# Turning the decays of a gated attention kernel on TensorE instead of VectorE

### Which function is being tuned?

```python
def _attn_ref(q, k, v, alpha):
    for t in range(S):
        state = alpha[:, :, t, :, None] * state + np.einsum('bhd,bhe->bhde', k[:, :, t], v[:, :, t])
        y[:, :, t] = np.einsum('bhd,bhde->bhe', q[:, :, t], state)

def _moe_ref(x, w_in, conv_w, w_out):          # d_model 384, d_ff 1024
    h = np.maximum(x @ w_in, 0.0)
    conv_out = ...                             # 3 taps along the tokens, per channel
    gate = 1.0 / (1.0 + np.exp(-conv_out))
    return h * gate @ w_out

def _moe2_ref(x, g_ln, w_ch1, w_ch2):          # d_ff 1536
    xn = (x - mu) / np.sqrt(var + 1e-06) * g_ln
    return x + np.maximum(xn @ w_ch1, 0.0) @ w_ch2
```

### What does the change do?

Alpha of the 18 later chunks is now loaded by tokens, in two parts per head (dimensions 0 to 31 and 16 to 47, so that it has the layout in which VectorE's block transpose leaves q and k), and is turned by four TensorE transposes into bank 0. This happens right behind the state update of the chunk two before it. VectorE scans it out of PSUM there, one chunk earlier than before. The row statistics of a window (`stat`) move from ahead of the third chunk's scores and mask to behind them, and the four reciprocals of a chunk (`inv`) stand together behind the scores of the chunk before it.

```diff
-            if f == LAG + 5:
+            if f == LAG + 7:
                 mlp += [("stat", j) for j in range(TPW)]
...
-        beside = {("cx", CT - 1): [("sc", A), ("kt", A)],
-                  ("z", 0): [("a", Bc)],
-                  ("z", 1): [("out", A), ("upd", A)],
-                  ("z", 2): [("x", A), ("inv", (Bc, 0)), ("inv", (Bc, 1))],
-                  ("proj2", 0): [("inv", (Bc, 2)), ("inv", (Bc, 3))],
-                  ("z", 3): [("qk", Bc)],
-                  ("proj2", 1): [("a", Cc)],
-                  ("proj2", 2): [("sc", Bc), ("kt", Bc)],
-                  ("z", 5): [("inv", (Cc, 0))],
-                  ("proj2", 3): [("out", Bc), ("upd", Bc)],
-                  ("z", 6): [("x", Bc), ("inv", (Cc, 1)), ("inv", (Cc, 2))],
-                  ("proj2", 4): [("inv", (Cc, 3))],
-                  ("z", 7): [("qk", Cc)],
-                  ("proj2", 5): [("a", An)],
-                  ("proj2", 6): [("sc", Cc), ("kt", Cc)],
-                  ("z", 9): [("inv", (An, 0))],
-                  ("proj2", 7): [("out", Cc), ("upd", Cc)],
-                  ("z", 10): [("x", Cc), ("inv", (An, 1)), ("inv", (An, 2))],
-                  ("proj2", 8): [("inv", (An, 3))],
+        def inverses(n):
+            return [("inv", (n, i)) for i in range(NI)]
+
+        beside = {("cx", CT - 1): [("sc", A), ("kt", A)] + inverses(Bc),
+                  ("turn", CT - 1): [("out", A), ("upd", A), ("a", Cc), ("x", A)],
+                  ("z", 2): [("qk", Bc)],
+                  ("proj2", 2): [("sc", Bc), ("kt", Bc)] + inverses(Cc),
+                  ("proj2", 3): [("out", Bc), ("upd", Bc), ("a", An), ("x", Bc)],
+                  ("z", 6): [("qk", Cc)],
+                  ("proj2", 6): [("sc", Cc), ("kt", Cc)] + inverses(An),
+                  ("proj2", 7): [("out", Cc), ("upd", Cc), ("a", An + 1), ("x", Cc)],
                   ("z", 11): [("qk", An)]}
...
-                    sp.wait_ge(a_turned, EARLY)
-                    sp.wait_ge(a_split, n - EARLY)
-                    by_fours(a_in, alpha, n, a_late)
+                    sp.wait_ge(a_turned, n)
+                    u = n % NCH
+                    for i in range(2):
+                        to = a_in[:, 0:HB].rearrange("s (h e) -> s h e", h=H)[:, :, i * Q:(i + 1) * Q]
+                        of = alpha[n // NCH:n // NCH + 1, :, u * P:(u + 1) * P, i * Q // 2:i * Q // 2 + Q].rearrange("b h s d -> s (b h) d")
+                        sp.dma_start(to, of).then_inc(a_late, 16)
...
-                        if n < EARLY:
-                            dve.wait_ge(a_turned, n + 1)
-                            steps = banks(n)[0]
-                        else:
-                            dve.wait_ge(a_late, 16 * NQ * (n - EARLY + 1))
-                            nc.vector.transpose(by_blocks(decay[n % 2]), blocks(a_in)).then_inc(a_split, 1)
-                            dve.wait_ge(a_split, n - EARLY + 1)
-                            steps = decay[n % 2]
+                        dve.wait_ge(a_turned, n + 1)
+                        steps = banks(n)[0]
...
             def a(g, n):
+                before = same_banks_before(n)
                 if n >= EARLY:
-                    return
-                pe.wait_ge(a_loaded[a_slot(n)], 16 * ([a_slot(u) for u in range(n + 1)].count(a_slot(n))))
-                before = same_banks_before(n)
-                if before >= 0:
+                    pe.wait_ge(a_late, 32 * (n - EARLY + 1))
+                    pe.wait_ge(decay_done, n)
+                    pe.wait_ge(krow_copied, updates_before(n - 1))
+                else:
+                    pe.wait_ge(a_loaded[a_slot(n)], 16 * ([a_slot(u) for u in range(n + 1)].count(a_slot(n))))
+                if 0 <= before < EARLY - 1:
...
                     if n >= EARLY:
-                        pe.wait_ge(decay_done, EARLY)
+                        pe.wait_ge(decay_done, min(n + 2, NCHUNK))
                         pe.wait_ge(krow_copied, updates_before(n))
```

More of the change, by code:

```diff
@@ L140, in window @@
                 mlp.append(("z", f))
-            if f == LAG + 5:
+            if f == LAG + 7:
                 mlp += [("stat", j) for j in range(TPW)]
         mlp += [("res", j) for j in range(TPW)]
-        beside = {("cx", CT - 1): [("sc", A), ("kt", A)],
-                  ("z", 0): [("a", Bc)],
-                  ("z", 1): [("out", A), ("upd", A)],
-                  ("z", 2): [("x", A), ("inv", (Bc, 0)), ("inv", (Bc, 1))],
-                  ("proj2", 0): [("inv", (Bc, 2)), ("inv", (Bc, 3))],
-                  ("z", 3): [("qk", Bc)],
-                  ("proj2", 1): [("a", Cc)],
-                  ("proj2", 2): [("sc", Bc), ("kt", Bc)],
-                  ("z", 5): [("inv", (Cc, 0))],
-                  ("proj2", 3): [("out", Bc), ("upd", Bc)],
-                  ("z", 6): [("x", Bc), ("inv", (Cc, 1)), ("inv", (Cc, 2))],
-                  ("proj2", 4): [("inv", (Cc, 3))],
-                  ("z", 7): [("qk", Cc)],
-                  ("proj2", 5): [("a", An)],
-                  ("proj2", 6): [("sc", Cc), ("kt", Cc)],
-                  ("z", 9): [("inv", (An, 0))],
-                  ("proj2", 7): [("out", Cc), ("upd", Cc)],
-                  ("z", 10): [("x", Cc), ("inv", (An, 1)), ("inv", (An, 2))],
-                  ("proj2", 8): [("inv", (An, 3))],
+        def inverses(n):
[8 more added lines that the diff above has]
+                  ("proj2", 7): [("out", Cc), ("upd", Cc), ("a", An + 1), ("x", Cc)],
                   ("z", 11): [("qk", An)]}
+        if Bc < EARLY:
+            beside["cx", CT - 1].insert(2, ("a", Bc))
         plan = []
@@ L287, in gated_attention_conv_mlp_kernel @@
         k_late = sem("k_late")
-        a_split = sem("a_split")
         q_split = sem("q_split")
@@ L440, in _ @@
             load_keys(AHEAD + 2)
+            load_decays(EARLY)
             for n in range(AHEAD + 2, NCHUNK):
-                if n + 1 < NCHUNK:
-                    load_decays(n + 1)
                 load_values(n)
+                if n + 2 < NCHUNK:
+                    load_decays(n + 2)
                 if n % (NCH // NW) == (AHEAD + 2) % (NCH // NW):
```

### What did one profiled run look like?

One profiled execution on the slowest core, in us unless ns is written; L12 is line 12 of the kernel. 1 busy time (PEld: TensorE's weight loads), 2 busy tenths in 40 slices (PEclk: granted clock), 3 DMA queues, 4 the chain that ended last, 5 costly groups with the idle time before them and its releaser, 6 DMA issues.

```text
span 691.7 us, 12888 instructions
## 1 busy us (share of the span) xinstructions
PE 642.3 (93%) x5141; PEld 610.0 (88%) x5141; DVE 520.8 (75%) x952; ACT 233.3 (34%) x470; POOL 83.2 (12%) x109
## 2 busy tenths in 40 slices
PE   6999899899998999899998999989999999999997
PEld 5888799899898998799987998979988898899897
DVE  6888876787986977779777879668798697438613
ACT  2566342254221531134312442215422253115310
POOL 2574311200001000100001000010000000000000
PEclk9999999999999999999999999999999999999999
DMA  8943035220352014330243203512044300100020
GB/s 188 260 115 91 23 75 139 65 81 1 73 145 84 10 36 104 82 91 1 51 99 82 80 1 69 126 45 72 7 93 120 84 9 17 31 1 34 2 34 34
DMA packets 123237, 47.65 MB, mean 69 GB/s; under 512 B 86799, under 2 KB 122410, under 8 KB 123178
## 3 DMA queue, kind: packets, MB, share of 16 engines
q1 hardware_dynamic: 113696, 34.23, 22.4%
q10 hardware_dynamic: 9482, 12.60, 5.5%
HBM read 37.37 MB, written 4.72 MB: 61 GB/s over the span
## 4 chain that ended last, share of the span: by engine, by line
PE 48%; DVE 37%; issue 6%; ACT 5%; POOL 2%; DMA 1%; ACTq 0%; DVEq 0%; SPq 0%
DVE k_main L685 6%; PE bank L946 4%; DVE cv L724 4%; PE bank L926 4%; PE bank L952 4%; PE bank L947 4%; PE bank L927 3%; PE bank L931 3%; DVE g_lo L764 3%; DVE decay L705 3%; PE bank L830 3%; DVE q_hat L697 3%; PE bank L856 3%; PE bank L967 2%; PE bank L966 2%
## 5 line engine op out<-in xcount | busy, mean ns | idle before, releaser
L596 ACT ACTIVATE g_hi<-bank 128x384 fp32r<-128x384 f32 x96 | 47.1, 491 | 233.8 <-PE bank L952 233.8
L764 DVE SCALAR_TENSOR_TENSOR g_lo<-bank,g_hi 128x384 fp32r<-128x384 f32 x96 | 51.7, 539 | 80.7 <-ACT g_hi L596 80.7
L946 PE MATMUL bank<-x_hi,w_ch_hi 128*128 128x384 f32 x288 | 102.2, 355 | 0.6 <-ACT x_hi L585 0.6
L947 PE MATMUL bank<-x_hi,w_ch_lo 128*128 128x384 f32 x288 | 98.0, 340 | 0.0
L967 PE MATMUL bank<-w_ch_lo,g_hi 128*128 128x384 f32 x288 | 97.1, 337 | 0.0
L724 DVE SCALAR_TENSOR_TENSOR cv<-h,small_t,cv 128x384 f32<-128x384 f32 x128 | 81.4, 640 | 20.7 <-ACT cv L573 13.4
L966 PE MATMUL bank<-w_ch_hi,g_hi 128*128 128x384 f32 x288 | 96.6, 335 | 0.0
L926 PE MATMUL bank<-g_hi,w_out_hi 128*128 128x384 f32 x192 | 67.3, 351 | 11.2 <-DVE g_hi L740 11.2
L685 DVE RECIPROCAL k_main<-decay 128x128 f32<-128x128 f32 x88 | 75.8, 912 | 0.0
L491 POOL TENSOR_SCALAR_AFFINE_SELECT sc<-sc 128x512 f32<-128x512 f32 x48 | 29.9, 648 | 377.6 <-ACT sc L547 377.6
L952 PE MATMUL bank<-x_lo,w_ch_hi 128*128 128x384 f32 x288 | 66.5, 339 | 0.0
(11 more groups left out here) (115 smaller groups left out, 1125.1 us busy)
## 6 DMA issues: line engine op xcount, KB each, us to landing
a_in<-in_alpha_dram SPq DMA_DIRECT2D x72, 96.0 KB, 2.4
q_in<-in_q_dram SPq DMA_DIRECT2D x72, 96.0 KB, 2.4
k_in<-in_k_dram SPq DMA_DIRECT2D x72, 96.0 KB, 2.4
v_in<-in_v_dram SPq DMA_DIRECT2D x24, 192.0 KB, 3.0
scratch<-scratch SPq DMA_DIRECT2D x128, 36.0 KB, 2.0
out_dram<-scratch ACTq DMA_DIRECT2D x24, 192.0 KB, 2.6
scratch<-in_moe_w_ch_dram ACTq DMA_DIRECT2D x9, 384.0 KB, 3.6
k_in<-in_k_dram SPq DMA_DIRECT2D x6, 192.0 KB, 4.7
```

What stands on the lines that cost most here:

```text
L764: nc.vector.scalar_tensor_tensor(out=g_lo[:, n % LAG, :], in0=ps_h[n % 2][:, 0:W], scalar=0.0, in1=g_hi[:, n % LAG, :].bitcast(F32), op0=A ...
L946: pe.matmul(dst, hi[:, wcols], x2_hi[:, c, :], start=c == 0, stop=False)
L947: pe.matmul(dst, lo[:, wcols], x2_hi[:, c, :], start=False, stop=False)
```

### What were the times without the change?

| what | value |
|---|---|
| time, median of 3 | 693.74 us (693.48 to 696.66) |
| time of the profiled execution | 693.48 us |
| its span in the profile | 691.7 us |
| mean granted clock of TensorE | 0.989 |
| TensorE matmuls busy | 642.3 us, 93% |
| VectorE busy | 520.8 us, 75% |
| ScalarE busy | 233.3 us, 34% |
| GpSimd busy | 83.2 us, 12% |
| span by the chain that ended last | PE 48%, DVE 37%, issue 6%, ACT 5%, POOL 2%, DMA 1% |

### What did the forecast say?

The prediction took TensorE to bound the kernel nearly everywhere; 22 us of its 26.2 us of waits won, minus 10.6 us for new transposes, gave 11.5 us gained, from 693.7 to 682 us, range 674 to 691.

### Did it help?

Faster: a run takes 3.1% less time than it did.

The changed kernel takes 672.32 us (672.23 to 673.12) against 693.61 us (693.3 to 696.66) for the kernel before: the ratio is 0.9686, with a 95% interval of 0.9658 to 0.9714.

What follows compares the result with a forecast made beforehand.

Steps and rivals of the forecast that it cites:

- the waits: TensorE's waits beside each window's second matmul pair: 13.7 us for the mask, 12.5 us for the keys; 85%, 22 us, would go.
- The 11 us before the projection at the windows' start: TensorE's wait before the projection at each window's start: 11.2 us, expected to stay, since the change doesn't touch it.
- the four reciprocals in a row: On VectorE behind the scores, 0.91 us each: they delay one tile's split by about 3.6 us, which two-bank rotation should cover.
- the sum: 26.2 us of waits, 22 us counted as won, minus 10.6 us of new TensorE work: 11.5 us gained.
- The price of the transposes: Four more 128x128 transposes per chunk on TensorE: 0.59 us for each of 18 chunks, 10.6 us.
- why the mask's wait would go: GpSimd's third-chunk mask stood behind the row statistics; in the new order it precedes them, so the 13.7 us wait goes.
- VectorE's 20.2 us are off the path: The 18 alpha transposes taken off VectorE, 20.2 us, count only through TensorE's waits.
- TensorE at 93%: TensorE is busy 93% of the span, so it bounds the kernel nearly everywhere.

### Why the direction was right and the size wrong

**The main cause.** In the half of each window that carries the attention, TensorE did not run at its own pace: it waited in turns for the keys on VectorE (12.5 us) and, by way of GpSimd's mask, for VectorE's late queue (13.7 us), and behind three of these waits its granted clock fell to half (5.1 us). The change removes the waits and the falls, mostly by the order and less by the turn on TensorE. With the new order alone, alpha still turned by VectorE, the kernel took 676.52 us, ratio 0.9729; with the turn on TensorE alone, in the old order, 683.63 us, ratio 0.9821; with both, 672.32 us, ratio 0.9686. The two gains, 2.7% and 1.8%, don't add up to the 3.1% of both, since they remove the same waits and the same falls of the clock. From the second window on, the order alone gives the same window lengths as the whole change, within 0.4 us. What the turn on TensorE adds to the new order lies almost wholly in the first window: 4.9 us of the 5.6 us between the two profiled executions, where with alpha on VectorE a wait was 1.4 us longer and a fall of the clock came with it.

**Right: the waits, in part by luck.** It was forecast that 22 us of these 26.2 us would go. TensorE's idle time fell from 691.7 - 642.3 = 49.4 us to 670.5 - 643.1 = 27.4 us, by 22.0 us. That the numbers meet is luck: all 26.2 us went, and some 4 us of other waits came at the start and in the first window. The 11 us before the projection at the windows' start stayed, as forecast. It was also forecast that the four reciprocals in a row would hold up nothing that TensorE needs. That holds from the second window on; in the first, TensorE waits 2.9 us before a turn of q, a wait that is not there with the reciprocals at their old places.

**Wrong: the sum.** From the 22 us, 10.6 us of new TensorE work were taken off, which left 11.5 us. This is the step that failed: TensorE's busy time grew by 0.8 us, not by 10.6. Three terms were mis-sized or missing:

- The price of the transposes was 7.4 us, not 10.6. The 0.59 us for four transposes was read from the chain of waits, which follows ends; the queue moved on after 0.41 us, 7.4 us for 18 chunks. With the transposes issued twice the kernel took 680.94 us, 8.6 us more, of which a fall of the clock in the first window made 1.7 us in the profiled execution.
- The granted clock was left out. In the kernel before it fell behind waits in three places, to the 1.2 GHz level, and cost 5.1 us of TensorE's time. The wait of 2.70 us for the mask at 452 us was followed by 3.5 us at 0.52. With the waits gone, so were the falls.
- A wait costs a little more than its record, since the record begins at the modelled end of the last matmul, and the next one starts before that end where it needn't wait. TensorE's timeline at the scores, with a wait in the kernel before and without one in the kernel after:

```profile
427.04 0.68 PE L971 MATMUL bank<-w_ch_hi,g_lo 128*128 128x384 f32 x3
429.38 1.16 PE L830 MATMUL bank<-q_hat,k_main 64*128 64x128 f32 x16 [1.66 <-DVE k_main L707]
```

```profile
434.44 0.68 PE L965 MATMUL bank<-w_ch_hi,g_lo 128*128 128x384 f32 x3
435.05 1.16 PE L824 MATMUL bank<-q_hat,k_main 64*128 64x128 f32 x16
```

The scores start 1.66 us behind the recorded end in the one and 0.07 us ahead of it in the other. For 18 waits that is an estimate of 1.3 us, which is counted as busy time.

Together: -22.0 + 7.4 - 5.1 - 1.3 = -21.0 us, against -21.2 us from span to span (with 8.6 us for the price it would be -19.8 us). The price was measured, the clock is read from the rows, and the last term is argued from the rows and was not tried by itself.

**Wrong: why the mask's wait would go.** The forecast put it down to the statistics that no longer stand ahead of the mask. Put back there, in the changed kernel, they cost nothing (672.65 us). Moved alone, in the kernel before, they took the mask's wait away and gained nothing (695.75 us, ratio 1.0005): 13.7 us of waits for the mask became 13.9 us of waits at the start of the next window, behind the residual additions. VectorE's queue was late by that much, and the move only chose where TensorE would notice. What took the mask's wait away was the rest of the change, with which the queue is no longer late there: with the turn on TensorE alone 5.7 of the 13.7 us remained; with alpha also turned and scanned a chunk earlier none did, the statistics and the reciprocals still at their old places.

**Half right: VectorE's 20.2 us are off the path.** They are off it inside the new order, except at the end of the window: there a transpose of alpha on VectorE makes TensorE wait 1.08 us per window, 6.5 us in all. Turned on TensorE, the three chunks of a window cost about as much, 3 x 0.41 = 1.2 us. In the old order the same 20.2 us did count, through the waits.

**The parts of the order.** Put together one by one, the parts give 683.63 us (the turn on TensorE alone), 678.64 us (alpha also loaded, turned and scanned a chunk earlier, with the outputs of a window's first chunk at their new place), 672.65 us (the four reciprocals also behind the scores) and 672.32 us (the statistics also behind the third mask). Without the new place of the reciprocals the scores still waited 8.1 us for the keys. That place works because the reciprocals now run while TensorE turns and multiplies other things, and VectorE's waits for TensorE moved to where TensorE has work ahead: 25.0 us of idle time stand before the reciprocals on VectorE, and the next scores no longer wait. In the first window of the profiled executions it costs 4.2 us (145.6 us with it, 141.4 us without it), by a wait of 2.9 us and a fall of the clock that didn't follow that wait each time, and the second to the seventh gain 9.2 us; the old place in the first window alone was not tried.

**The share of busy time said little.** TensorE at 93% was read as the bound nearly everywhere, but the chain before was 37% VectorE's. The Trainium skill, "Perfetto Trace Analysis", section "Identifying the Most-Contended Engine", says that the busy share of matmuls is not a good measure of how close a kernel is to the roofline, because they are pipelined. The trace agrees in this: three matmuls that are recorded with 0.68 us of busy time hold the queue for 0.52 us where another such matmul follows. Time at half clock counts as busy as well.

### What carries over to other kernels?

When two engines that run their queues in order wait for each other in turns, a single item that is moved takes its wait along: look for the end of the stage at which the late queue is noticed, and count what still stands on it there. Take out of that last stretch what can run a stage earlier, and put an engine's long work where it waits anyway. A wait of the engine at the limit is worth its record, a small overlap that is counted as busy time (0.07 us here), and sometimes a stretch at half clock, while a new instruction on it costs the time until the next one can start, not its duration.

### What did the runs show of the hardware that was not expected?

Behind waits of 1.7 to 2.7 us TensorE's granted clock fell to half here, but not behind each. Of two waits of 1.67 and 1.66 us for the keys in the kernel before, the one that ended at 348.17 was followed by full clock; 1.4 us behind the one that ended at 429.38 the clock fell to half for 3.4 us, and the 128x384 matmuls stood 0.32 us apart in place of 0.17 us (columns as in the slices above):

```profile
430.75:434.20 3.45, 3.45 (x12) 3.45 (x12) 2.41 (x7) 1.40 (x3) 1.34 (x2) 0.51 0.48 100
```

Of three waits of 2.7 us for the mask, two were followed by such a fall and the one that ended at 128.64 was not. The wait of 2.9 us in the first window was followed by no fall in the profiled execution of the changed kernel, and by one with the statistics put back; with the transposes issued twice it was 2.5 us long and a fall followed too. The kernel whose statistics alone were moved, with waits of up to 2.4 us between 100 and 600 us, had a mean clock of 0.979 to 0.987 in its executions, and the changed kernel, whose waits between 150 and 600 us are 0.8 us at most, 0.994 to 0.997.

Four 128x128 float32 transposes in a row take TensorE's queue 0.41 us, though each has a duration of 0.273 us.
